# Attention and two mixture layers in one kernel: the common tile's scores in three passes a part in place of four

## The edit

For the seven pairs after the first, the common tile's scores are computed from two new tiles. `k_both` holds the high keys of the even head in rows 64 to 127 and those of the odd head in rows 0 to 63; `q_both` holds the low queries of the even head in rows 64 to 127, columns 0 to 63, those of the odd head in rows 0 to 63, columns 64 to 127, and zeros elsewhere. One pass `q_both` x `k_both` takes the place of the two passes with `q_lo`. Both tiles are filled by four SBUF to SBUF DMAs per pair, issued by SyncE after the second store of reciprocals (`store_recip(h - 1, 1)`) and before the next load of values; TensorE waits for all four before the common tile. A memset zeroes `q_both` once, and one semaphore of VectorE's start is merged into another.

```diff
+            k_both, q_both = allocate(s, [
+                ("k_both", [PARTS, SEQ], F32R),
+                ("q_both", [PARTS, PARTS], F32R)])
...
@@ sync engine
+            def load_both(p):
+                h = 2 * p
+                sp.wait_ge(k_hi_done, 2 * (h + 1))
+                sp.wait_ge(s_ready, 3 * (PAIR * (p - 1) + COMMON + 1))
+                for a in range(2):
+                    sp.dma_start(f32(k_both[rows_of(1 - a), :]),
+                                 f32(k_st[(h + a) % KRING][rows_of(1), :])).then_inc(both_loaded, 16)
+                sp.wait_ge(*q_there(h + 1))
+                sp.wait_ge(const_done, 7)
+                sp.dma_start(f32(q_both[rows_of(1), 0:DIM]),
+                             f32(q_lo[0][rows_of(1), COMMON * PARTS:COMMON * PARTS + DIM])).then_inc(both_loaded, 16)
+                sp.dma_start(f32(q_both[rows_of(0), DIM:PARTS]),
+                             f32(q_lo[1][rows_of(1), DIM:PARTS])).then_inc(both_loaded, 16)
...
                 if p >= 1:
                     shift(h - 2, 0)
                     store_recip(h - 1, 1)
+                if p >= 1:
+                    load_both(p)
                 sp.wait_ge(v_split, h + 1)
                 load_v(h + 1)
...
@@ GpSimd
+            nc.gpsimd.memset(f32(q_both[:]), 0.0).then_inc(const_done, 1)
             pool.wait_ge(const_done, 6)
...
@@ TensorE
             def score(pair, i, j):
+                if i == COMMON and pair >= 1:
+                    for a in range(2):
+                        t = i - COMMON * a
+                        ks = k_st[(2 * pair + a) % KRING][:, SCORE_KEYS[j]:SCORE_KEYS[j + 1]]
+                        nc.tensor.matmul(scores(j), q_hi[a][:, t * PARTS:(t + 1) * PARTS], ks, start=(a == 0), stop=False)
+                    nc.tensor.matmul(scores(j), q_both[:], k_both[:, SCORE_KEYS[j]:SCORE_KEYS[j + 1]], start=False,
+                                     stop=True).then_inc(s_ready, 1)
+                    return
...
+                if i == COMMON and pair >= 1:
+                    pe.wait_ge(both_loaded, 64 * pair)
...
@@ VectorE, start
-            nc.vector.memset(sums[:, :, 2], EPS).then_inc(eps_set, 1)
-            dve.wait_ge(eps_set, 1)
-            dve.wait_ge(scale_set, 4)
+            nc.vector.memset(sums[:, :, 2], EPS).then_inc(scale_set, 1)
+            dve.wait_ge(scale_set, 5)
```

More of the change, by code:

```diff
@@ L285, in build @@
         const_done = sem("const_done")
-        eps_set = sem("eps_set")
         scale_set = sem("scale_set")
@@ L306, in build @@
         q_hi_late_done = sem("q_hi_late_done")
+        both_loaded = sem("both_loaded")
         s_ready = sem("s_ready")
```

## The program it belongs to

```python
def _attn_ref(q, k, v):                       # 2 x 8 heads, 1152 rows, 64 columns
    B, H, S, D = q.shape
    factor = 2
    scale = 1.0 / np.sqrt(D)
    q_pool = q.reshape(B, H, S // factor, factor, D).mean(axis=3)      # 576 queries
    scores = scale * np.matmul(q_pool, k.transpose(0, 1, 3, 2))
    scores = scores - np.max(scores, axis=-1, keepdims=True)
    attn = np.exp(scores)
    attn = attn / (np.sum(attn, axis=-1, keepdims=True) + 1e-09)
    return np.matmul(attn, v).astype(np.float32)

def reference(**kwargs):
    ...
    x = np.ascontiguousarray(attn_out.transpose(0, 2, 1, 3)).reshape(B * S, H * D)
    x = _moe_ref(x=x, **moe_kwargs)           # (sigmoid(x wg) * (x wv)) wo
    return _moe2_ref(x=x, **moe2_kwargs)      # eight experts, router weights normalised 8 times
```

## Where the time went without the edit

| | before |
|---|---|
| median of 3 runs | 1239.59 us |
| span of the profiled execution | 1236.8 us |
| TensorE (PE) busy | 1226.6 us (99%) |
| VectorE (DVE) busy | 790.3 us (64%) |
| ScalarE (ACT) busy | 585.9 us (47%) |
| GpSimd (POOL) busy | 645.7 us (52%) |
| chain that ended last | PE 89%, ACT 5%, POOL 2%, issue 2%, DMA 1% |

### Its profile

How to read it: one execution, slowest core, us unless ns; L and a number is a source line. 1 busy time by engine, 2 the same in 40 slices (tenths; PEclk the granted TensorE clock), 3 DMA queues, 4 the chain that set the end, 5 groups by cost and what they waited for, 6 DMA issues and landing times.

```text
span 1236.8 us, 19909 instructions
## 1 busy us (share of the span) xinstructions
PE 1226.6 (99%) x7613; PEld 1132.0 (92%) x7613; DVE 790.3 (64%) x1694; ACT 585.9 (47%) x1228; POOL 645.7 (52%) x525
## 2 busy tenths in 40 slices
PE   8999999999999999999999999999999999999999
PEld 7998989999999899989999999998998998998998
DVE  7998999986863145775475375375376476466444
ACT  7999999944433244444353243243243243233221
POOL 6688888738962475554254264254254254254220
PEclk9999999999999999999999999999999999999999
DMA  6777777501121431221221221221221222222112
GB/s 169 120 121 121 121 121 120 96 18 34 52 70 34 125 98 35 78 77 51 69 86 52 68 85 52 69 86 51 69 81 56 69 72 66 69 69 69 52 34 94
DMA packets 98831, 95.25 MB, mean 77 GB/s; under 512 B 14512, under 2 KB 73200, under 8 KB 98736
## 3 DMA queue, kind: packets, MB, share of 16 engines
q1 hardware_dynamic: 98416, 93.63, 30.9%
q10 hardware_dynamic: 320, 0.34, 0.1%
HBM read 88.47 MB, written 2.40 MB: 73 GB/s over the span
## 4 chain that ended last, share of the span: by engine, by line
PE 89%; ACT 5%; POOL 2%; issue 2%; DMA 1%; DVE 0%; SPq 0%; POOLq 0%; DVEq 0%
PE bank L1291 14%; PE bank L1293 13%; PE bank L1292 13%; PE bank L1545 11%; PE bank L1546 11%; PE bank L1547 11%; PE bank L1171 3%; PE bank L1144 3%; PE bank L1184 2%; ACT probs L1659 2%; PE bank L1257 2%; PE bank L1259 2%; PE bank L1258 2%; PE bank L1185 2%; ACT pT_hi L1573 2%
## 5 line engine op out<-in xcount | busy, mean ns | idle before, releaser
L2253 DVE TENSOR_TENSOR c<-bank,c 128x256 f32<-128x256 f32 (+1 forms) x448 | 197.3, 457 | 281.4 <-PE bank L1293 274.8
L1072 POOL TENSOR_TENSOR w_lo<-w_raw,w_hi 128x512 fp32r<-128x512 f32 x128 | 163.7, 1300 | 287.7 <-ACT w_hi L1573 287.7
L1546 PE MATMUL bank<-w_lo,h_hi 128*128 128x512 f32 x578 | 225.2, 390 | 0.0
L1545 PE MATMUL bank<-w_hi,h_hi 128*128 128x512 f32 x578 | 225.1, 390 | 0.0
L1547 PE MATMUL bank<-w_hi,h_lo 128*128 128x512 f32 x578 | 224.4, 388 | 0.0
L1865 ACT ACTIVATE h_hi<-c 128x256 fp32r<-128x256 f32 (+1 forms) x256 | 112.5, 445 | 160.3 <-DVE c L2253 160.0
L1547 PEld LDWEIGHTS bank<-w_hi,h_lo 128*128 128x128 f32 x578 | 108.5, 188 | 22.9
L1573 ACT ACTIVATE c<-bank 128x256 f32<-128x256 f32 (+1 forms) x64 | 26.3, 410 | 214.7 <-PE bank L1293 214.7
L1545 PEld LDWEIGHTS bank<-w_hi,h_hi 128*128 128x128 f32 x578 | 108.6, 188 | 20.8
L1546 PEld LDWEIGHTS bank<-w_lo,h_hi 128*128 128x128 f32 x578 | 108.6, 188 | 20.1
L2018 DVE TENSOR_REDUCE part_min<-bank 128x1 f32<-128x288 f32 (+2 forms) x216 | 108.8, 552 | 21.4 <-PE bank L1185 19.4
(11 more groups left out here) (210 smaller groups left out, 3140.4 us busy)
## 6 DMA issues: line engine op xcount, KB each, us to landing
w_raw<-in_moe_w SPq DMA_DIRECT2D x64, 512.0 KB, 3.6
w_raw<-in_moe_w SPq DMA_DIRECT2D x64, 256.0 KB, 3.1
q_raw<-in_q SPq DMA_DIRECT2D x30, 288.0 KB, 4.7
k_raw<-in_k SPq DMA_DIRECT2D x30, 288.0 KB
wo_raw<-in_moe_w_out SPq DMA_DIRECT2D x16, 384.0 KB, 3.3
v_raw<-in_v SPq DMA_DIRECT2D x16, 288.0 KB, 4.6
gv_raw<-in_moe_w_gate SPq DMA_DIRECT2D x12, 256.0 KB, 3.0
gv_raw<-in_moe_w_val SPq DMA_DIRECT2D x12, 256.0 KB, 3.6
```

The costliest lines, as they stand in the source:

```text
L1072: ins = nc.gpsimd.tensor_tensor(w2_lo[:, u % 2, c], w2_raw[:, c], f32(w2_hi[:, u % 2, c]), ALU.subtract)
L1545: nc.tensor.matmul(dst, hh, wh, start=(first and c == 0), stop=False)
L1546: nc.tensor.matmul(dst, hh, wl, start=False, stop=False)
L2253: nc.vector.tensor_tensor(dst[:, 0:w], bank[:, (u + b) % 3, 0:w], other[:, 0:w], ALU.add).then_inc(done, 1)
```

## Forecast, written ahead of the run

The prediction took the per-tile loop of TensorE, VectorE and ScalarE, with the scores on its path, as the bound. Adding 59.5 us of waits and removing 3.8 us gave +56 us: 1296 us, range 1272 to 1318 us.

## Timing with the edit

The edit cost 6.0% of the run time.

The changed kernel takes 1313.95 us (median of 4 runs, 1312.27 to 1316.42) where the kernel before takes 1239.39 us (4 runs, 1238.82 to 1240.56) beside it: 74.6 us more, a ratio of 1.0603 with a 95% interval of 1.059 to 1.0615. The forecast was slower, 1296 us, with a range of 1272 to 1318 us.

What follows compares the result with a forecast made beforehand.

Steps and rivals of the forecast that it cites:

- The gain: At the common tile, dropping three of twelve TensorE passes on the path saves 0.54 us a pair, 3.8 us in all.
- a wait for copies that are late: Before the common tile, copies issued behind the second reciprocal store land at 181 to 183 us, wanted at 173.33.
- The size of the wait: TensorE stands 8 to 10 us before the common tile in seven pairs; taken as 8.5 us each, 59.5 us.
- The clock: A clock falling in TensorE's new idle stretches would add some us; no size was given.
- the sum: Over seven pairs, 59.5 us of waits added and 3.8 us of passes removed: +56 us.
- Later tiles: Tiles after the common tile can't give the wait back, since they too run at the loop's pace; no size.
- The other side: Copies before the common tile aren't held by the store, land in about 3 us: 3.8 us shorter, 1236 us; faster 0.07.

## Review

### Why the prediction was right

**The gain was 3.8 us, as forecast.** The prediction took a pass's worth from the distance of starts at the common tile (2.17 us for twelve passes) and put all of three passes on the path, for seven pairs. With the third pass run on a tile that is there anyway, so that nothing has to be copied or waited for (it leaves out the common tile's low products), the kernel took 1234.19 us against 1238.01: 3.8 us, and 2.5 to 5.3 by the interval.

**The main cause of the 74.6 us is a wait for copies that are late because the stores of the reciprocals, 640 pieces of four bytes each and two of them in a pair, are under way with them.** The prediction read from the trace of before that this store takes 13.3 us to land, that other transfers issued around it land with it, and that the copies would be issued about 5 to 3 us before the common tile wants them. In the changed kernel TensorE stood for 67.7 us in seven waits, each ended by the last of the copies. With both stores written in 128 runs of 20 bytes and everything else left alone (the rows then get the wrong scales), the kernel took 1245.8 us, and those waits fell to 9.8 us. With only the two copies of 16 KB each it took 1302.2 us, so it isn't the volume, which accounts for some 12 us. With those small copies issued from ScalarE's queue, 1.1 to 2.4 us after the store, it took 1301.9 us, so it isn't the place in one queue. With the four copies issued ahead of the second store it still took 1296.7 us, and they landed at least 3.5 us after the first store had; how the two stores share in this isn't shown.

**The size of the wait was a little low.** The prediction took 8.5 us a pair, 59.5 in all; the seven were 67.7 us, 9.7 each, from 7.8 to 12.4, and the longest is in the pair whose second store took 15.4 us to land. With the two small copies alone they were 55.3 us. The prediction put the copies' landing right behind the store's, and it was there: in one pair the store landed at 100.3 us and the common tile began at 101.4.

**The clock was named and left out of the sum, and that is the term that was missing.** The prediction said only that a clock falling in the idle stretches "would add some us". The granted clock of 60 to 340 us was 0.88 in place of 1.00. The passes after each wait ran at the lower of its two levels, 1.2 and 2.4 GHz, after TensorE had stood for 7.8 to 12.4 us: a 128x288 pass took 442 ns where it took 290 before. The Trainium skill, "TensorE: Matmul & The Clock Gate", section "Part 1: The HAM clock gate", says that an idle TensorE falls back to the lower level and comes back under work; the trace agrees. From the common tile to the next one it was 5.71 us in the mean, where 4.23 less the 0.54 saved, 3.69 us, were due: 2.02 us a pair, 14 us in all. With 60 transposes of a constant run ahead of each wait the granted clock was 1.00, the same stretch took 3.73 us, and the kernel took 1294.6 us, 19 us less than without them. By the profiled spans it is 22.4 us less: 13.8 in the passes after the waits, and 8.6 in the stops themselves, which were 59.1 us in place of 67.7.

The terms add up: 67.7 us of waits and 14 us of slow work after them, less 3.8 us, are 78 us, and the profiled spans differ by 77.8 (the medians by 74.6). Against these spans the forecast of +56 us was 22 us short, 8 in the waits and 14 in the clock; the range allowed for it, with 4 us to spare. The kernel with the 60 transposes, in which the clock doesn't fall, is the case that the sum describes: 59.1 us of stops less 3.8 are 55.3, and its span is 55.4 us above that of the kernel before.

**Later tiles gave nothing back**, as the prediction said: the waits and the slow passes add up to the whole difference of the spans. The exponential of the common tile needs its scores, and the wait stands ahead of them, so VectorE (82.4 us for the common tile's scores) and ScalarE (99.7 us for the transposes, 22.1 before) waited with TensorE.

**The other side, copies that land in about 3 us, is real once they are issued elsewhere.** With GpSimd writing the small pieces and the keys' copies issued in two places where no store is under way they land in 3.4 us, and the kernel takes 1235.2 us against 1238.5: the change's idea is worth 3.3 us (2.1 to 4.7 by the interval), and it is the place of the copies that made it 75 us slower.

### What to carry to other kernels

Before a wait is put on a DMA, look in the trace at how long the transfers issued near that place take to land now, not at their size: here a slow store that nobody waited for was next to free until something with a deadline was issued while it was under way. Scattered pieces of four bytes are the first thing to look for. Swapping the order gained 17 of the 75 us here and another engine's queue nothing; issuing in a quiet stretch, and letting a compute engine write the small tile, removed the waits. When an idle stretch of several us comes into TensorE's loop, put the slow passes behind it into the sum as well: here they came to 2 us for each wait of 9.7.

### What had not been expected of the hardware

- A transfer issued just ahead of the slow store, rather than behind it, is late too: with the four copies ahead of the second store the common tile still waited 48.0 us in seven pairs, and the time was 1296.7 us, though the first store had landed at least 3.5 us before the last copy did. In the kernel before, the copy issued 0.6 us ahead of it had taken 13.8 us.
- Landing falls threefold with fewer pieces at the same size: 2.5 KB in 640 pieces took 13.1 us, in 128 pieces 4.5 us, and the copies between partitions of 144 KB that run beside it went from 8.7 to 3.5 us.
- Copies that are off the path and land in time can still take a gain of 3.8 us back: both keys' copies at a pair's start gave 1238.1 us, with single runs from 1235.6 to 1245.6, and with one of them moved to the end of the pair before it was 1235.2 us. The path isn't shown.
- Work added to an engine that waits can make the kernel faster: 60 more transposes a pair, 19 us less, since the passes after the wait then ran at the upper level of the clock.
